# Own term on the score tiles' diagonal, filled by GpSimd, scores copied over it by a mask; rewritten prologue and routing

**Profiler page.** One profiled execution on the slowest core, in us unless ns is written; L12 is line 12 of the kernel. 1 busy time (PEld: TensorE's weight loads), 2 busy tenths in 40 slices (PEclk: granted clock), 3 DMA queues, 4 the chain that ended last, 5 costly groups with the idle time before them and its releaser, 6 DMA issues.

```text
span 776.2 us, 13361 instructions
## 1 busy us (share of the span) xinstructions
PE 720.7 (93%) x5026; PEld 648.4 (84%) x5026; DVE 417.3 (54%) x659; ACT 300.7 (39%) x616; POOL 129.0 (17%) x121
## 2 busy tenths in 40 slices
PE   4599999999338999999999999999999999999995
PEld 3598999998228999999999998898898988988885
DVE  6688888887665666565445444423324233243231
ACT  4266666665225556555435544202202022021120
POOL 3534433340134232000000000010020110200102
PEclk9699999999759999999999999999999999999999
DMA  9988878951037575543343340000010000100001
GB/s 143 157 155 141 138 133 135 150 132 33 17 102 238 163 223 162 157 122 106 99 133 110 93 130 0 1 27 15 1 41 1 20 21 1 41 0 11 32 0 41
DMA packets 148683, 66.49 MB, mean 86 GB/s; under 512 B 119560, under 2 KB 146320, under 8 KB 148624
## 3 DMA queue, kind: packets, MB, share of 16 engines
q1 hardware_dynamic: 132752, 51.44, 30.8%
q0 software_dynamic: 3072, 9.54, 3.3%
q10 hardware_dynamic: 12800, 4.72, 2.6%
HBM read 56.14 MB, written 9.54 MB: 85 GB/s over the span
## 4 chain that ended last, share of the span: by engine, by line
PE 90%; DVE 3%; issue 3%; DMA 1%; POOL 1%; SPq 1%; ACT 1%; DVEq 0%; POOLq 0%; ACTq 0%
PE bank L1319 22%; PE bank L1321 22%; PE bank L1320 22%; PE bank L1347 4%; PE bank L1360 3%; PE bank L1425 3%; PE bank L1400 3%; PE bank L1405 3%; PE bank L1415 3%; PE bank L1380 2%; PE bank L1370 1%; DMA x_got<-x_tokens,slot_tok 1%; PE bank L1485 1%; DVE low_hot L1140 1%; POOL rku L560 0%
## 5 line engine op out<-in xcount | busy, mean ns | idle before, releaser
L1319 PE MATMUL bank<-bh,mh 128*128 128x512 f32 x324 | 127.4, 393 | 0.0
L1321 PE MATMUL bank<-bh,ml 128*128 128x512 f32 x324 | 126.7, 391 | 0.0
L1320 PE MATMUL bank<-bl,mh 128*128 128x512 f32 x324 | 125.7, 388 | 0.0
L623 POOL DMA_INDIRECT out_dram<-o_put,slot_tok x24 | 25.2, 1052 | 440.3 <-DVE o_put L1289 440.3
L1298 DVE TENSOR_TENSOR g<-bank,g 128x512 f32<-128x512 f32 x36 | 24.9, 692 | 122.6 <-ACT g L847 122.6
L1240 DVE SCALAR_TENSOR_TENSOR hl<-bank,hh 128x432 fp32r<-128x432 f32 x64 | 38.9, 607 | 77.6 <-ACT hh L802 73.2
L1319 PE MATMUL bank<-xh,w1h 128*128 128x432 f32 x192 | 71.8, 374 | 2.2 <-DVE xl L1193 2.2
L1321 PEld LDWEIGHTS bank<-bh,ml 128*128 128x128 f32 x324 | 60.6, 187 | 14.3
L1320 PEld LDWEIGHTS bank<-bl,mh 128*128 128x128 f32 x324 | 60.8, 188 | 13.1
L1319 PEld LDWEIGHTS bank<-bh,mh 128*128 128x128 f32 x324 | 60.9, 188 | 12.4
L847 ACT COPY g<-bank 128x512 f32<-128x512 f32 x36 | 21.1, 587 | 126.9 <-PE bank L1321 126.9
(11 more groups left out here) (191 smaller groups left out, 1395.3 us busy)
## 6 DMA issues: line engine op xcount, KB each, us to landing
w_raw<-in_moe_w_dram SPq DMA_DIRECT2D x79, 384.0 KB
raw_w<-in_w_dram SPq DMA_DIRECT2D x32, 144.0 KB, 4.1
raw_k<-in_k_dram SPq DMA_DIRECT2D x32, 144.0 KB, 4.4
raw_r<-in_r_dram SPq DMA_DIRECT2D x32, 144.0 KB, 4.5
vals<-in_v_dram SPq DMA_DIRECT2D x32, 144.0 KB, 3.4
x_tokens<-x_rows ACTq DMA_DIRECT2D x32, 144.0 KB, 3.8
w_raw<-in_moe_w_out_dram SPq DMA_DIRECT2D x3, 384.0 KB
x_got<-x_tokens,slot_tok POOLq DMA_INDIRECT x24
```

Source lines behind the costliest of these rows:

```text
L623: pool.indirect_dma_start(out=out, out_offset=bass.IndirectOffsetOnAxis(ap=slot_tok[:, n:n + 1], axis=0), in_=o_put[:, n % SB, :], in_offs ...
L1319: pe.matmul(dst, sh, mh_, start=first, stop=False)
L1320: pe.matmul(dst, sh, ml_, start=False, stop=False)
L1321: return pe.matmul(dst, sl_, mh_, start=False, stop=last)
```

**Old kernel.**

| what | us |
| --- | --- |
| runs: median (lowest to highest of 3) | 777.75 (777.35 to 778.68) |
| profiled execution, its own time | 777.89 |
| its span in the trace | 776.2 |
| PE busy | 720.7 (93%) |
| DVE busy | 417.3 (54%) |
| ACT busy | 300.7 (39%) |
| POOL busy | 129.0 (17%) |

**Computes.**

```python
# linear attention with decay; per step t, for all batches and heads
cur = np.einsum('bhd,bhe->bhde', u[None] * kt, vt)
y[:, :, t] = np.einsum('bhd,bhde->bhe', rt, state + cur)
state = wt[:, :, :, None] * state + np.einsum('bhd,bhe->bhde', kt, vt)
# mixture of 8 experts, top 1, gate from a softmax of cosine similarities / tau
expert_idx = np.argmax(logits, axis=1)
h = np.maximum(x[mask] @ w1[e], 0.0)          # 384 -> 1024
out[mask] = gate_w[mask, None] * (h @ w2[e])  # 1024 -> 384
# last stage
h = np.maximum(np.maximum(x @ w1, x @ w2), x @ w3)   # 384 -> 768
return h @ w_out                                     # 768 -> 384
```

**Modification.**

**Own term (all steps but the first).** `own_v` and its matmuls are gone for n >= 1. `score` has a buffer for each parity of n with all six chunks. POOL writes it whole by one `affine_select` over 128 x 1536: the own factor on each tile's diagonal, 0 elsewhere (`own_diagonal`). DVE then copies the scores over it where `later` is set (`copy_predicated` in `mask`). The mask of n >= 1 waits for the select. Step 0 keeps `own_v` and its matmuls, with a score buffer cleared by DVE.

```diff
-                pool.tensor_tensor(out=own_v[:, n % 2, :, :, 0:D], in0=vals[:, n % RING, :, :, 0:D],
-                                   in1=own[:, n % 2].unsqueeze(3).broadcast_to([P, CH, 2, D]), op=ALU.mult
-                                   ).then_inc(own_v_ready, 1)
+            def own_diagonal(n):
+                pool.wait_ge(own_sum, n + 1)
                 if n >= 2:
                     pool.wait_ge(mixed, 2 * (n - 1))
+                pool.affine_select(
+                    out=score[:, n % 2].rearrange("q c i t -> q (c i) t"),
+                    in_=own[:, n % 2].rearrange("q c i -> q (c i)").unsqueeze(2).broadcast_to([P, CH * 2, P]),
+                    compare_op=ALU.is_equal, fill=0.0, base=0, pattern=[[0, CH * 2], [-1, P]],
+                    channel_multiplier=1).then_inc(own_ready, 1)
...
                 if n:
-                    dve.wait_ge(mixed, s - 1)
+                    dve.wait_ge(own_ready, n + 1)
                 for i in range(2):
-                    dve.tensor_tensor(score[:, h, i].rearrange("q c t -> q (c t)"), bank[2 + i][:, 0:HALF * P],
-                                      later[:, :, :].rearrange("q c t -> q (c t)"), ALU.mult).then_inc(masked, 1)
+                    dve.copy_predicated(score[:, n % 2, HALF * h:HALF * (h + 1), i],
+                                        later[:, :, :].bitcast(I32),
+                                        bank[2 + i][:, 0:HALF * P].rearrange("q (c t) -> q c t", c=HALF)).then_inc(masked, 1)
...
-                pe.wait_ge(own_v_ready, n + 1)
-                for c in range(HALF):
-                    for i in range(2):
-                        pe.matmul(y_of(h, i, c), own_v[:, n % 2, HALF * h + c, i], ident[:, :], start=False,
-                                  stop=False)
+                if n == 0:
+                    pe.wait_ge(own_ready, 1)
```

```diff
+            pe.wait_ge(warm_ok, 1)
+            for _ in range(START_WARM):
+                pe.matmul(bank[7][:, 0:P], ones[:, :], ones[:, :], start=True, stop=True)
...
-                if n + 1 < ALL:
+                if n + 1 < ALL and n:
                     own_of(n + 1)
+                if n == 0:
+                    own_of(0)
                 mask(n, 1)
                 if n == 0:
-                    embeddings()
+                    rows_matrix()
+                    own_of(1)
```

```diff
+                if n > 1 and n % PAIRS == 0:
+                    add_dots(n // PAIRS - 1)
+                    largest_of(n // PAIRS - 1, after)
+                if n > PAIRS and n % PAIRS == 1:
+                    first_of(n // PAIRS - 1, after)
                 if n + 1 < ALL:
                     keys_of(n + 1)
...
+            dve.wait_ge(hots, 1)
+            mark(dve.tensor_copy(count[:, 0:1], cum[:, 0:1, NT - 1]))
+            mark(dve.tensor_tensor(count[:, 1:], cum[:, 1:, NT - 1], cum[:, 0:E - 1, NT - 1], ALU.subtract))
+            dve.tensor_copy(slot_tok[:, :], bank[0][:, 0:NT]).then_inc(listed, 1)
...
-            dve.wait_ge(hots, 1)
-            listed_in = bank[0][:, 0:LISTED * NT].rearrange("q (x c) -> q c x", x=LISTED)
-            after(dve.tensor_reduce(out=listf[:, :], in_=listed_in, axis=AX, op=ALU.add))
-            dve.tensor_copy(slot_tok[:, :], listf[:, :]).then_inc(listed, 1)
...
             def flip(t):
                 pe.wait_ge(gathered[t % XG], 16 * (t // XG + 1))
                 if t >= 2:
                     pe.wait_ge(xs_ok, t - 1)
+                    pe.wait_ge(xl_ok, min(t - 1, reach(0)))
...
             for t in range(reach(0)):
                 flip(t)
+                stay_warm(TILE_WARM)
...
+            def first_x(t):
+                width = min(P, SLOT - P * t)
+                src = bank[t % 2][:, 0:DM].rearrange("q (c t) -> q c t", c=KD)
+                act.wait_ge(x_flipped, t + 1)
+                act.copy(xh[:, :, P * t:P * t + width], src[:, :, 0:width]).then_inc(xh_ok, 1)
```

More of the change, by code:

```diff
@@ L527, in after @@
                 pool.wait_ge(pool_seq, seq[0])
+            after(pool.memset(ident[:, :], 0.0))
+            pool.affine_select(out=ident[:, :], in_=ident[:, :], compare_op=ALU.not_equal, fill=1.0, base=0,
+                               pattern=[[-1, P]], channel_multiplier=1).then_inc(consts, 1)
             for n, fill in (("w", 1.0), ("k", 0.0), ("r", 0.0)):
@@ L753, in _ @@
             act.wait_ge(mixed, HALVES)
-            act.wait_ge(own_v_ready, ALL)
-            act.wait_ge(hot_ready, 1)
-            for c in range(EARLY):
+            act.wait_ge(own_ready, ALL)
+            act.wait_ge(hot_kept, 1)
+            for c in range(3):
+                high_chunk(0, c)
+            act.wait_ge(placed, 1)
+            act.wait_ge(iotas, 6)
+            act.activation(high_parts[:, :, 0, :], high_hot[:, :, :], ACT.Copy, scale=tok_low[:, 0:1]
+                           ).then_inc(numbered, 1)
+            for c in range(3, EARLY):
                 high_chunk(0, c)
@@ L871, in after @@
                 settle()
+            dve.memset(ones[:, :], 1.0).then_inc(warm_ok, 1)
             dve.memset(decay[:, :, 0:1], 0.0).then_inc(decay_set, 1)
@@ L1427, in rows_of @@
                 ins.then_inc(x_turned, 1)
-            for name in "wkr":
-                turn_raw(0, name)
+            turn_raw(0, "w")
+            for _ in range(NEXT_WARM):
+                pe.matmul(bank[7][:, 0:P], ones[:, :], ones[:, :], start=True, stop=True)
+            embeddings()
+            turn_raw(0, "k")
+            turn_raw(0, "r")
             turn_raw(1, "w")
@@ L1471, in _, with stay_warm @@
                     pe.wait_ge(low_made, m // (NT // 4) + 1)
-                ins = pe.matmul(bank[0][:, 0:LISTED * NT], low_hot[:, m, :],
-                                high_parts[:, m, :, :].rearrange("q x c -> q (x c)"), start=(m == 0),
-                                stop=(m == NT - 1))
+                for x in range(LISTED):
+                    ins = pe.matmul(bank[0][:, 0:NT], low_hot[:, m, :], high_parts[:, m, x, :],
+                                    start=(m == 0 and x == 0), stop=(m == NT - 1 and x == LISTED - 1))
             ins.then_inc(hots, 1)
+            def stay_warm(times):
+                for _ in range(times):
+                    pe.matmul(bank[7][:, 0:NT * E], ones[:, :], flat, start=True, stop=True)
+            stay_warm(LIST_WARM)
             pe.wait_ge(table, 1)
@@ L1498, in up @@
                     if f == 0:
[L1499 removed]
+                        pe.wait_ge(xl_ok, KD * i + q + 1 + MORE if not isinstance(i, int) or i else reach(0))
                     part = slice(f * P, (f + 1) * P)
```

301 lines of the change are left out of this document (162 added, 139 removed).

**After the run.** The kernel now needs 2.5% less time.

The changed kernel takes **757.8 us** (median of 4 runs, 756.63 to 759.78) against 777.55 before on the same chips: ratio 0.9748, 95% interval 0.9723 to 0.9773. That is faster; the forecast was 763.3 with a range of 744 to 775. The profiled execution took 756.63 us, its span is 754.9, against 777.89 and 776.2.

What follows compares the result with a forecast made beforehand. PE was taken as the bound (90% of the span ends on it), DVE close behind in the attention and the chain in the routing. −6.0 + 1.0 + 5.1 − 2.6 − 12.0 = −14.5 gave 763.3 us, range 744 to 775.

Steps and rivals of the forecast that it cites:

- The mechanism: Attention steps: DVE's prefix scan, with two SBUF operands, stands until GpSimd's select is through, 1.18 us each step.
- Rival (a): Attention: the select does not hold up the scan, 13 steps are 1.10 us shorter each; 746.0 us, chance 0.25.
- Rival (b): Attention masks: the predicated copy is dear, 0.87 us instead of 0.47; 770.3 us, chance 0.12.
- Rival (c): Attention: the select is long, at 3.76 us the steps are +29.4; 793.9 us, chance 0.10.
- (d): Routing: the warm-up matmuls leave PE's clock at half; 766.1 us, its chance counted within the forecast's 0.51.
- Steps 1 to 13: +1.0: Attention: each step shortened by 1.10 us and lengthened 1.18 by the scan's wait, +0.08 a step, +1.0 us.
- +5.1: Attention: the argmax by batch puts 1.7 us of DVE operations into the steps for each of three batches, +5.1 us.
- −2.6: Last attention steps, 14 and 15: bound by PE, each loses its 1.30 us of own-term matmuls, −2.6 us.
- The prologue, "−6.0": Start to the first mask of step 1 (at 40.20): 2.3 and 3.7 us saved, −6.0, ends −3 and −8.5.
- the scan [...] gets in only then: Prologue: GpSimd works without a gap to 28.0, and the scan that started at 30.33 starts then, 2.3 us earlier.
- The routing, "−12.0": Routing and experts' start: 6.2 + 0.6 + 2.4 + 2.8 us saved, −12.0, ends −8 and −14.
- The clock, "2.8": Experts' start: added matmuls fill PE's gaps and lift its clock, 2.8 us saved, nothing if they don't.

Runs made afterwards that it cites:

- experiments 1: The kernel before with only the select and the predicated copy, in all 16 steps, and nothing else of the change; 776.96 us, ratio 0.999.
- experiment 2: The changed kernel with one more wait on GpSimd: the select starts only when the same step's prefix scan is done; 751.88 us.
- run 9: The changed kernel with the fifth and sixth weight chunks loaded at the conversion of the list instead of before the routing; 756.23 us.
- experiment 6: The changed kernel without the matmuls on ones in the routing (28 behind the list, 4 behind each of the first four tiles); 759.39 us.
- experiment 8: The changed kernel with the fifth and sixth weight chunks loaded behind the slot table instead of before the routing; 761.0 us.
- experiment 12: The kernel of Experiments 11 with the argmax's three two-input comparisons and products moved between keys and receptance, where GpSimd does nothing; 745.33 us.
- 10: The changed kernel with DVE's three subtractions of the first weight chunks moved ahead of the slot table, beside the first gather's issue; 758.06 us.
- 3: The changed kernel with the select in two parts: 4 of 12 tiles at once, the other 8 behind the prefix scan; 749.19 us.
- 4: The changed kernel with the argmax of all four batches behind the last step, the dots' sums staying in the attention; 758.35 us.
- 5: The changed kernel with the select split as in 3 and the argmax's operations spread ahead of the second mask of three successive steps; 748.87 us.
- 7: The changed kernel without the 36 and 10 matmuls on ones in the prologue; 758.96 us.
- Experiments 11: The kernel of 5 with 10, 12, 24 and 9 instead of 4 each matmuls on ones behind the first four tiles' transposes; 746.54 us.

**Why the prediction was right, and where its terms were off.**

**The mechanism held.** The select takes 1.57 us (1.58 predicted), the scan is held to 2.77 (2.95 predicted), the step takes 10.55 (10.7), the idle of PE is 1.09 (1.3), and experiments 1 and 2 show it by giving it alone and by taking it away. The Trainium skill, SBUF — State Buffer, section "Who interferes with whom", has the rule of the shared pair of ports: the trace agrees, 2766 ns against 1771. Of the Trainium skill, GPSIMD Engine Reference, section "4.1 Engine selection", the estimate of 1.28 us was too low; 1.57 was measured.

**Rival (a)** falls by the scan's 2.77 and by experiment 2: with the scan free the kernel is 6 us faster, so the select did hold it. Of the evidence against (a), the copy of the earlier trace rows counts for little: it has one input, no run has it with GpSimd at rest, and the 558 ns beside the select are the shortest of any run. **Rival (b)** falls: a predicated copy of 128x384 from PSUM is 580 ns, the pair 1.04 to 1.07 against 1.02, far from the 1.4 that (b) needs. **Rival (c)** falls with the select's 1.57. **(d)** falls too: the clock is 1.00 from 214 to 229 us.

**"Steps 1 to 13: +1.0"** was −1.8. Of the step itself −0.08 instead of +0.08 makes −1.0, because the scan was held 1.00 and not 1.18; step 1 took 9.75 (32.50 to 42.25), since its select (34.33 to 35.87) was over before its scan began (36.16). **"+5.1" for the argmax** is what the rows show: a step with the dots' sum and `largest_of` is 11.58 (63.38 to 74.96) and one with `first_of` 11.21 (74.96 to 86.17), 1.03 and 0.66 above the plain 10.55, 1.69 for a batch. The second batch's step with `first_of` is 11.63 (118.84 to 130.47): there `fore_set` stood for 1.55 us and the scan then took 1.77. That is the 0.4 that −1.8 and 5.1 lack to the 3.6 measured. **"−2.6"** was −2.4.

**The prologue, "−6.0",** was −7.7, within its ends, but not by its terms. GpSimd's first product comes 3.1 us earlier (15.26), not 1.9. The step that failed is "the scan [...] gets in only then", behind the select: it started at 24.00, ahead of the select, 6.3 us earlier than before and not 2.3, and the select stood behind it for 1.4 us. From there to the mask it was 8.50 us and not 6.1: the scan, beginning beside a product (23.65 to 25.05), took 2.67, and PE's 20 matmuls with the state took 2.40, at a granted clock of 0.78 from 25 to 30 us, where run 9 has 1.31. So 1.4 were saved there and not 3.7. Two misses of 4.0 and 2.3 us cancel in part; that the sum came so near is luck. Which of the prologue's many changes made the scan early was not tried.

**The routing, "−12.0",** was −14.8, the term that was off most. To the list's conversion 6.7 (6.2 predicted); this is read from the rows, and no run takes it apart. From there to the first gather 0.47 instead of 1.14, which the prediction didn't have; what held GpSimd in the kernel before wasn't tried. From the gather to the first expert matmul 10.26 instead of 11.96, 1.7 less where 0.6 was predicted. Two steps failed there. "The first gather then takes 5.76 as before" did not hold: it takes 3.45 where nothing lies before it (experiment 6), of which difference experiment 9 gives 1.5 to the two loads. But this isn't what counted, since the fourth tile came 8.9 us behind the first gather's issue in both kernels. What counted is the way from the fourth tile to the first matmul, 3.06 us before (227.05 to 230.11) and 1.35 now (213.13 to 214.48): the whole 1.7. Experiment 6, at half clock like the kernel before, has 1.70 there (215.42 to 217.12), so 1.4 come from the new way and 0.35 from the clock. I had given the rounding by tile 0.6 "since DVE still copies each tile".

**The clock, "2.8",** had nearly the right size and half a wrong cause. Stall and clock together were 5.7 (5.2 predicted), so the clock 3.3. But without the matmuls on ones only 1.6 us come back (experiment 6). The other 1.9 came, by the rows there, with the removal of the stall, which I had counted at its own 2.42 alone.

**"Expert and MLP stages: 0"** and the weight loads at 0 hold; experiment 8 shows that the latter have an edge: issued 2.3 us behind the first gather instead of beside it they cost 3 us.

**What to carry to other kernels.**

When work moves from the bound engine to one that shares a port with the next in line, look at what that engine's neighbour is doing at that moment: here a wait that starts the select behind a scan was worth 6 us, and the own term without it about 1. An operation moved between two stretches that one engine bounds gains nothing; it has to go into that engine's idle time, and only one that does not share a port with what the neighbour does just then. Of several tiles that arrive in a row the last one needed sets the time, so cut its way to its user before shortening the first (here 1.7 us against nothing).

**What was not expected of the hardware.**

A tensor_scalar over 128x6 with one input from SBUF takes 156 ns, but up to 1552 in the changed kernel, and 0.59 us in experiment 12 beside a select that had begun 0.07 us earlier. In the changed kernel's own steps it stood once in fourteen, at 121.90, 0.02 us behind the select's start; where it began 0.01 us behind it took its 0.15. Not every operation with one input stands: in the changed kernel's step above the sum of `own_of` (87.10, 0.74 us) ran beside GpSimd's product of 86.34 to 87.76, and the reciprocal at 89.40 beside the select, both at their usual duration. Which do and which don't wasn't settled. The hold works in both directions: the select of 25.00 lasted 3.02 us instead of 1.57, behind a scan that had begun at 24.00 and ended at 26.67. The select reads 12 elements a partition, each 128 times over, and holds the scan all the same.

Where PE's clock stands at the experts' start differs between versions with the same matmuls on ones: full in the changed kernel and in experiments 9 and 10, half for the first seven to ten in 2, 3, 4, 5 and 7, for five in 8. Experiments 11 and 12, which leave hardly any idle time ahead of them, have it at full. Whether they have it in every execution stays open.
